# Dummy products of the identity at the start of the attention stage's TensorE program

## The edit

Ten products of the identity are put ahead of the first scores, behind a wait for the identity, and seven between the first scores and the loop over the tiles, whose first product reads the first masked scores.

```diff
+            pe.wait_ge(ident_ready, 1)
+            keep_awake(pe, 10)
             scores(0)
-            pe.wait_ge(ident_ready, 1)
+            keep_awake(pe, 7)
             for t in range(NT):
                 if t > 1:
                     x_transposes(t - 2)
```

## What the kernel has to compute

```python
# attention, q, k, v: (2, 8, 768, 64), blocks of the sequence
intra = (qb @ kb.T * Dmask) @ vb             # per batch and head
inter = (qb * lam_pow) @ kv_state
out[:, :, sl] = intra + inter
kv_state = lam_block * kv_state + (kb * rev_pow).T @ vb
# experts, x: (1536, 512)
e = argmax(x @ w_gate);  p = softmax(x @ w_gate)[e]
x = p * (relu(x @ w1[e]) @ w2[e])
# dense pair
h = x @ w_in
out = (h - tanh(h)) @ w_out
```

## Baseline

| quantity | value |
|---|---|
| time, median of three | 523.7 us |
| profiled execution, its own time | 523.49 us |
| its span | 521.7 us |
| granted TensorE clock, mean | 0.997 |
| PE busy | 505.0 us (97%) |
| DVE busy | 359.0 us (69%) |
| POOL busy | 316.9 us (61%) |
| ACT busy | 267.9 us (51%) |
| chain that ended last | PE 92%, DVE 2%, issue 1%, POOL 1%, DMA 1%, ACT 1% |

### Its profile

One profiled execution on the slowest core, in us unless ns is written; L12 is line 12 of the kernel. 1 busy time (PEld: TensorE's weight loads), 2 busy tenths in 40 slices (PEclk: granted clock), 3 DMA queues, 4 the chain that ended last, 5 costly groups with the idle time before them and its releaser, 6 DMA issues.

```text
span 521.7 us, 10780 instructions
## 1 busy us (share of the span) xinstructions
PE 505.0 (97%) x3803; PEld 447.8 (86%) x3804; DVE 359.0 (69%) x538; ACT 267.9 (51%) x517; POOL 316.9 (61%) x255
## 2 busy tenths in 40 slices
PE   5999899999999999999999999999999999999994
PEld 4888889999999999999788888888888888888883
DVE  6556645654454545544699999979987757997771
ACT  7333646666665666665545555454443443544431
POOL 4667078555545555555498989958755544865543
PEclk9999999999999999999999999999999999999998
DMA  8899368778777777773800000001000000100002
GB/s 318 307 300 330 128 187 279 223 204 236 231 199 236 206 223 237 195 233 98 293 33 1 0 2 0 1 0 61 21 1 1 0 1 20 42 21 1 1 0 80
DMA packets 32297, 64.57 MB, mean 124 GB/s; under 512 B 3568, under 2 KB 7664, under 8 KB 32256
## 3 DMA queue, kind: packets, MB, share of 16 engines
q1 hardware_dynamic: 30304, 57.71, 34.9%
q0 software_dynamic: 1952, 6.33, 3.6%
HBM read 57.73 MB, written 6.29 MB: 123 GB/s over the span
## 4 chain that ended last, share of the span: by engine, by line
PE 92%; DVE 2%; issue 1%; POOL 1%; DMA 1%; ACT 1%; DVEq 0%; ACTq 0%
PE bank L329 27%; PE bank L331 27%; PE bank L330 27%; PE bank L1196 3%; PE bank L1169 2%; PE bank L1216 1%; PE bank L1181 1%; PE bank L1207 1%; PE bank L1225 1%; DMA x_sorted<-token_rows,tokid 1%; POOL w_l L622 0%; PE bank L1381 0%; PE bank L1286 0%; POOL x_sorted L637 0%; POOL out_dram L670 0%
## 5 line engine op out<-in xcount | busy, mean ns | idle before, releaser
L622 POOL TENSOR_TENSOR w_l<-wst,w_h 128x512 fp32r<-128x512 f32 x64 | 86.9, 1358 | 78.4 <-ACT w_h L755 78.3
L678 POOL TENSOR_SCALAR big<-h_sq 128x512 uint8<-128x512 f32 x48 | 80.2, 1671 | 36.4 <-ACT h_sq L850 36.1
L692 POOL TENSOR_TENSOR g_l<-g,g_h 128x512 fp32r<-128x512 f32 x46 | 61.2, 1329 | 42.9 <-ACT g_h L860 42.9
L329 PE MATMUL bank<-wo_h,g_h 128*128 128x512 f32 x192 | 75.5, 393 | 0.1
L331 PE MATMUL bank<-wo_l,g_h 128*128 128x512 f32 x192 | 75.1, 391 | 0.0
L330 PE MATMUL bank<-wo_h,g_l 128*128 128x512 f32 x192 | 74.6, 389 | 0.0
L331 PE MATMUL bank<-x_l,win_h 128*128 128x512 f32 x188 | 74.3, 395 | 0.0
L329 PE MATMUL bank<-x_h,win_h 128*128 128x512 f32 x188 | 73.9, 393 | 0.0
L330 PE MATMUL bank<-x_h,win_l 128*128 128x512 f32 x188 | 73.7, 392 | 0.0
L329 PE MATMUL bank<-xs_h,w_h 128*128 (+1 forms) x256 | 70.8, 277 | 1.1 <-DVE xs_l L1063 1.1
L329 PE MATMUL bank<-h_h,w_h 128*128 128x232 f32 x256 | 70.3, 275 | 0.0
(11 more groups left out here) (155 smaller groups left out, 1111.8 us busy)
## 6 DMA issues: line engine op xcount, KB each, us to landing
wst<-in_w_dram SPq DMA_DIRECT2D x128, 256.0 KB
qk_in<-in_qk_t_dram SPq DMA_DIRECT2D x12, 512.0 KB, 5.7
kv_in<-in_kv_dram SPq DMA_DIRECT2D x12, 512.0 KB, 4.8
win<-in_w_in_dram SPq DMA_DIRECT2D x8, 512.0 KB, 4.7
wo<-in_w_out_dram SPq DMA_DIRECT2D x8, 512.0 KB, 8.4
token_rows<-x_sb SPq DMA_DIRECT2D x12, 256.0 KB, 5.7
x_sorted<-token_rows,tokid POOLq DMA_INDIRECT x12, 4.3
out_dram<-rows,tokid POOLq DMA_INDIRECT x12
```

The source lines that it names most:

```text
L329: pe.matmul(dst, lh, rh, start=start, stop=False, skip_group_check=True)
L622: pool.tensor_tensor(w2_l[:, j % STG], wst2[:, j % STG], w2_h[:, j % 2].bitcast(F32), ALU.subtract).then_inc(w2l_ready, 1)
L678: pool.tensor_scalar(big[:, f % 2], h_sq[:, f % 2], T * T, None, ALU.is_ge).then_inc(big_ready, 1)
L692: pool.tensor_tensor(g_l[:, f % 2], g[:, f % 2], g_h[:, f % 2].bitcast(F32), ALU.subtract).then_inc(gl_ready, 1)
```

## Timing with the edit

Change in run time: -0.3%.

| | before | after |
|---|---|---|
| median, twenty executions each | 524.31 us | 523.02 us |
| range | 523.18 to 525.95 us | 521.63 to 524.12 us |
| ratio after / before | | 0.997, 95% interval 0.996 to 0.998 |
| span of the profiled execution | 521.7 us | 521.8 us |

The change takes about 1.3 us off, 0.3%. The profiled execution of after, whose own time is 523.58 us, is no shorter than the one of before (523.49 us), so the two profiles can't show the gain at their ends; they can show it stage by stage.

A forecast was written before the change was run, and what follows sets the result against it. TensorE was taken to bound the attention from 8.5 us on, starting slowly. Tile 2's scores near 11.5 instead of 13.49 us save 1.9: 523.7 - 1.9 = 521.8 us, between 520.8 and 523.7, 0.83 for within 0.5%.

The forecast's parts named there:

- The main cause: Start of the attention: dummies move TensorE's slow warming into its wait for the first queries until 5.05 us; 1.9 us saved.
- Ten dummies end near 5.8 us, the last one or two fast: Ahead of the first scores: dummies of about 0.47 us at the slow pace; the scores then end near 7.0, not 7.13.
- The seven fill the wait until 8.6 us, just when the first masked half is ready: Between first scores and tile loop: seven dummies take 1.6 us; tile 1's scores then end near 10.3 instead of 11.6.
- the 11.5 of the sum: Attention: tile 2's scores start near 11.5 us instead of 13.49, 1.9 us saved, less if tile 2's queries come late.
- What ends last is VectorE's second masked half at 10.30 us, which doesn't move: Attention, tile 0: this half, over at 10.30 us, ends last; 0.15 us of latency and two groups follow it.
- The two groups from there to tile 2's scores: TensorE behind the second masked half: groups that took 1.90 us (11.59 to 13.49) take half the time.
- The change of the pace in the kernel before: TensorE in the attention: pace changes near 13 us, after some four to five busy microseconds that follow idling.
- All after it is a chain of TensorE, so the gain reaches the end: Behind tile 2's scores: a chain of TensorE at 92%, so the 1.9 us should reach the end, 521.8 us.
- The strongest way to the other side: Dummies don't quicken the pace in time: first outputs start at 11.5 instead of 8.5, 525.8 us; chance of slower 0.04.

The follow-up runs named there:

- a second series on another occasion: The changed kernel with ten and seven dummies timed once more, no edit, against the kernel before: 522.05 us, ratio 0.9963 (0.9948 to 0.9979).

## Afterwards

### Why the prediction was right, and which of its terms were off

The prediction was 521.8 us, a gain of 1.9 us on 523.7, and a change within half a per cent. Measured were 523.02 against 524.31 us, a ratio of 0.997 (0.996 to 0.998), a gain of 1.3 us; a second series on another occasion gave 0.9963 (0.9948 to 0.9979), 1.9 us. So of the 1.2 us between the forecast time and the measured one, 0.6 come from the time before, which had been taken from three executions, and 0.6 from the gain.

**The main cause** is the one that it named. TensorE runs at about half its pace for its first microseconds of work. The dummies put that stretch into the time in which it waits for the first queries, and tile 1's scores take 1.16 us instead of 2.08. What shows it is the kernel with all seventeen dummies made small: as many instructions, slow scores as before, ratio 1.0003 (0.9988 to 1.0018). A kernel with the same count of instructions and an early pace, timed on the same chip, had 0.9962 (0.9949 to 0.9975).

**Ten dummies end near 5.8 us, the last one or two fast.** In the changed kernel they ended at 5.98 and 5.97, all slow, 0.46 us each, as forecast for the slow pace. With three full and four small products behind them, in another execution, they ended at 5.77, the last one fast. In the five profiles with ten full dummies ahead, all begun at 1.40 or 1.41 us, the pace rose near 5.5, 6.0, 6.1, 6.2 and 7.5 us; the last of these is the first profile of the changed kernel. There the first scores ended at 7.86 instead of 7.0, and VectorE's first masked half began 0.22 us later than before (7.91 against 7.69). The Trainium skill, in "TensorE: Matmul & The Clock Gate", section "Part 1: The HAM clock gate (the "warmup" mystery)", says that sustained work releases a throttled clock and that the moment moves from run to run; by that rule the lead differs by execution, and the profiles agree, 2 us apart at most.

**The seven fill the wait until 8.6 us, just when the first masked half is ready.** This term was mis-sized. The masked half was ready at 8.60 and 8.41 us in the two profiles of the changed kernel; the seven held the outputs back until 9.54 and 8.93. So tile 2's scores started at 12.28 and 11.66 us instead of the 11.5 of the sum: 1.21 and 1.83 us saved where 1.9 was forecast. With the seven taken out they started at 11.60 at the full pace, after an idle of 1.57 us. So the seven aren't needed for the pace.

**What ends last is VectorE's second masked half at 10.30 us, which doesn't move.** Right where the first outputs aren't late: with the ten alone, tile 0's second outputs began behind it, at 10.55 (the half ended at 10.49). With seven dummies as well it was TensorE's own queue, at 11.22 and 10.61. The two groups from there to tile 2's scores, put at half of 1.90 us, took 1.05, as not all of their time halves; the terms of the sum give 11.4 us, and it said near 11.5. The change of the pace in the kernel before was put near 13 us. It came near 13.5, since the products of the state at 12.49 take 1.07 us there and 0.63 after; no term of the sum hangs on that.

**All after it is a chain of TensorE, so the gain reaches the end.** It holds on the average, but it is the weakest step. In the first profile of the changed kernel 1.21 us of lead had become 0.84 at the end of the attention and 0.06 at the first gathered rows, because that gather took 4.34 us from issue to use and the one of before 3.56; in the second, 1.83 us had become 1.15 there, and the span ended 1.4 us sooner than before. And a shift of the code can take more than the lead. With ten dummies ahead and three between, tile 2's scores started 1.8 us early and the kernel took 0.25% more than before (526.31 against 524.0 us); its profile has stops of 1.74 us ahead of the dense stage and of 0.68 us in the attention that wait for no engine and no data that the profile shows. Four almost empty products more, and both stops were gone and the ratio was 0.9962. With the ten alone the pace rose just as early, and the ratio was 1.0003 (0.9983 to 1.0023). The prediction didn't see this term; with seventeen dummies it happened to be near nothing, and that was luck.

What these stops wait for is likely code. The page of before has 25 packets on the queue "instruction", 0.41 MB, so 16.4 KB each, and after has 26:

```profile
q8 instruction: 25, 0.41, 0.3%
```

The Trainium skill, in "Runtime: NRT & Kernel Launch", section "Instruction fetch mechanics", says that engines refill their code in blocks of 16 KiB, that crossing a block's edge is mostly hidden, and that a taken branch to code outside what is held forces a fetch first. The size agrees with the Trainium skill; that it is hidden doesn't hold for the 1.74 us here, if it is this. No run tied one packet to one stop. That four almost empty products take about 3 us off is shown. That they do it by moving the real work in the stream, and not by the 0.2 us that they fill, is argued, and so is the fetch.

The strongest way to the other side, at 525.8 us, was a pace that doesn't rise in time. In the five profiles with ten full dummies ahead it always rose before the first outputs, the latest near 7.5 us.

### What to carry to other kernels

Work that nobody reads, put where TensorE waits for its first data, moves its slow start off the path; what it saves is bounded by the next thing that doesn't move, here a masked half of VectorE. Size it by the slow duration of one dummy, and leave slack where real work is waiting, since the pace rises at a moment that differs by one to two microseconds between executions. A change of well under one per cent should be timed beside one that only shifts the code by the same count of instructions: here three kernels that started tile 2's scores within 0.25 us of each other (11.46, 11.60 and 11.69) ended at 0.9962, 1.0003 and 1.0025.

### What the runs showed of the hardware that wasn't expected

- The granted clock reads 1.00, the level of 2.4 GHz, in the profile's rows also where the same products take 2.08 us instead of 1.16 and a dummy 0.46 instead of 0.235, factors of 1.8 and 2.0, near the two between the levels of 1.2 and 2.4 GHz. In this case the durations show the slow pace and the clock column doesn't.
- An idle of 1.57 us behind 5.7 us of work left the pace as it was.
- With seventeen small products (64 columns of weights, 8 of data) in place of the full ones the pace stayed slow: the scores at 4.62 and at 9.73 us both took 2.08 us, and it rose near 12.1 us, against 13.5 before the change.
- Sixteen records of TensorE more or less at the start of its program moved the time by about 3 us; the longest stop that came with them, 1.74 us, stood 240 us later.
- With the ten dummies alone, six of twelve executions took 2.1 to 3.7 us longer than their span, the stretch from the first to the last instruction; in the 35 of before beside them it was 1.7 to 1.8. What adds it isn't shown.
